# Attention on one core: the first tile of each pair exponentiated and masked in two column halves

### Which function is being tuned?

```python
def _attn_ref(q, k, v, tau):          # q, k, v: (4, 8, 576, 64) float32
    scores = scale * np.matmul(q, k.transpose(0, 1, 3, 2))
    thresh = np.max(scores, axis=-1, keepdims=True) - tau
    scores = np.where(scores >= thresh, scores, -1000000000.0)
    scores = scores - np.max(scores, axis=-1, keepdims=True)
    attn = np.exp(scores)
    attn = attn / (np.sum(attn, axis=-1, keepdims=True) + 1e-09)
    return np.matmul(attn, v)
...
# then: h = x @ w_in; g = h - tanh(h); x = g @ w_out     (2304 tokens, 512 -> 2048 -> 512)
# then: each token through the one expert of 8 that its gate picks
```

### What does the change do?

The first tile of each pair (a = 0) has its exponential made by two ScalarE instructions of 288 columns, each of which counts up a new semaphore, and its mask by two VectorE instructions, each of which waits for its half. Each half leaves its row sum in a column of its own; a third column holds the epsilon, and the sum over the last axis takes all three. The second tile is as before. There is one more memset at the start.

```diff
-        rowsum = sb1("rowsum", [P, TILES * ITERS, 2])
+        rowsum = sb1("rowsum", [P, TILES * ITERS, 3])
...
-            pool.memset(rowsum[:, :, :], EPS).then_inc(step_const, 1)
+            pool.memset(rowsum[:, :, 1:2], 0.0).then_inc(step_const, 1)
+            pool.memset(rowsum[:, :, 2:3], EPS).then_inc(step_const, 1)
...
-                act.activation(two(prob[r][:, a * SEQ:a * SEQ + SEQ]), score[a], ACT.Exp,
-                               bias=negmax[:, a, 0:1]).then_inc(exp_ready, 1)
+                tile = two(prob[r][:, a * SEQ:a * SEQ + SEQ])
+                if a == 1:
+                    act.activation(tile, score[a], ACT.Exp, bias=negmax[:, a, 0:1]).then_inc(exp_ready, 1)
+                else:
+                    for half in range(2):
+                        act.activation(tile[:, half, :], score[a][:, half, :], ACT.Exp, bias=negmax[:, a, 0:1]).then_inc(half_ready, 1)
...
-                n = TILES * it + 2 * g + a
-                dve.wait_ge(exp_ready, n + 1)
+                n, G = TILES * it + 2 * g + a, GROUPS * it + g
+                tile = two(prob[r][:, a * SEQ:a * SEQ + SEQ])
                 if a == 0:
-                    dve.wait_ge(thr_ready, GROUPS * it + g + 1)
-                tile = two(prob[r][:, a * SEQ:a * SEQ + SEQ])
-                dve.scalar_tensor_tensor(tile, score[a], thr[:, a:a + 1], tile,
-                                         ALU.is_ge, ALU.mult, accum_out=rowsum[:, columns(n, 1), 0]).then_inc(prob_ready, 1)
+                    dve.wait_ge(thr_ready, G + 1)
+                    for half in range(2):
+                        dve.wait_ge(half_ready, 2 * G + half + 1)
+                        last = dve.scalar_tensor_tensor(tile[:, half, :], score[a][:, half, :], thr[:, a:a + 1], tile[:, half, :],
+                                                        ALU.is_ge, ALU.mult, accum_out=rowsum[:, columns(n, 1), half])
+                else:
+                    dve.wait_ge(exp_ready, G + 1)
+                    last = dve.scalar_tensor_tensor(tile, score[a], thr[:, a:a + 1], tile,
+                                                    ALU.is_ge, ALU.mult, accum_out=rowsum[:, columns(n, 1), 0])
+                last.then_inc(prob_ready, 1)
```

More of the change, by code:

```diff
@@ L210, in build @@
         wouthi_rest = sem("wouthi_rest")
-        scores_ready, max_ready, thr_ready, exp_ready, prob_ready = sem("scores_ready"), sem("max_ready"), sem("thr_ready"), sem("exp_ready"), sem("prob_ready")
+        scores_ready, max_ready, thr_ready, half_ready, exp_ready, prob_ready = sem("scores_ready"), sem("max_ready"), sem("thr_ready"), sem("half_ready"), sem("exp_ready"), sem("prob_ready")
         q_scaled, qlow_ready, scale_step, first_split = sem("q_scaled"), sem("qlow_ready"), sem("scale_step"), sem("first_split")
@@ L467, in _ @@
             load_qk_hi(0, 0, 0)
-            PHASE1_CONST = 3 + 1 + 4 + 4 + 2
+            PHASE1_CONST = 3 + 1 + 4 + 4 + 2 + 1
             pool.memset(pad_rows[:, :], 0.0).then_inc(step_const, 1)
@@ L483, in _ @@
             for h in range(2):
-                pool.wait_ge(step_const, 10 + 2 * h)
+                pool.wait_ge(step_const, 11 + 2 * h)
                 for s in range(2):
```

### What does the profiler show before the change?

One profiled execution on the slowest core, in us unless ns is written; L12 is line 12 of the kernel. 1 busy time (PEld: TensorE's weight loads), 2 busy tenths in 40 slices (PEclk: granted clock), 3 DMA queues, 4 the chain that ended last, 5 costly groups with the idle time before them and its releaser, 6 DMA issues.

```text
span 1045.0 us, 20899 instructions
## 1 busy us (share of the span) xinstructions
PE 991.8 (95%) x6545; PEld 865.1 (83%) x6546; DVE 513.8 (49%) x1137; ACT 347.7 (33%) x651; POOL 456.4 (44%) x378
## 2 busy tenths in 40 slices
PE   4999999999999999999999999995699999999994
PEld 3888888888899899898898998995588888888883
DVE  4888888888846435335354354344122222322221
ACT  3777777777711211211211111111122222222220
POOL 4866977778302002113012021005585756647640
PEclk9999999999999999999999999998799999999998
DMA  7676467673453320300200200007898887887600
GB/s 246 225 244 205 160 219 234 238 232 97 110 180 85 111 61 1 86 7 30 61 0 30 60 0 30 1 1 286 267 393 268 256 277 249 252 268 245 233 32 20
DMA packets 62700, 156.73 MB, mean 150 GB/s; under 512 B 11070, under 2 KB 23486, under 8 KB 58432
## 3 DMA queue, kind: packets, MB, share of 16 engines
q1 hardware_dynamic: 42640, 79.30, 24.7%
q0 software_dynamic: 16992, 71.33, 19.1%
q10 hardware_dynamic: 3024, 5.53, 1.8%
HBM read 139.78 MB, written 17.66 MB: 151 GB/s over the span
## 4 chain that ended last, share of the span: by engine, by line
PE 89%; DMA 2%; issue 1%; DVE 1%; POOL 1%; ACT 0%; SPq 0%; DVEq 0%; POOLq 0%; ACTq 0%
PE psum L763 20%; PE psum L771 18%; PE psum L917 12%; PE psum L897 12%; PE psum L675 8%; PE psum L707 8%; PE psum L689 7%; PE psum L907 2%; PE psum L832 1%; PE psum L886 1%; DMA routed<-pad_rows 1%; PE psum L824 1%; DMA w_sb<-w_experts 1%; DMA routed<-rows,slot 0%; POOL w_sb L594 0%
## 5 line engine op out<-in xcount | busy, mean ns | idle before, releaser
L594 POOL TENSOR_TENSOR w_sb<-w_raw,w_sb 128x1024 f32 (+1 forms) x64 | 151.0, 2383 | 89.7 <-DMA w_sb<-w_experts 88.8
L1201 DVE TENSOR_TENSOR g<-psum,tanh 128x384 f32<-128x384 f32 x96 | 53.5, 557 | 210.8 <-ACT tanh L1006 210.7
L1006 ACT ACTIVATE tanh<-psum 128x384 f32<-128x384 f32 x96 | 47.2, 492 | 281.0 <-PE psum L763 281.0
L763 PE MATMUL psum<-x_hi,win_hi 128*128 128x384 f32 x384 | 132.5, 345 | 0.0
L763 PE MATMUL psum<-x_hi,win_lo 128*128 128x384 f32 x384 | 129.4, 337 | 0.0
L763 PE MATMUL psum<-x_lo,win_hi 128*128 128x384 f32 x384 | 129.1, 336 | 0.0
L897 PE MATMUL psum<-w_sb,xt_hi 128*128 x368 | 119.8, 407 | 1.8 <-DVE xt_lo L1348 1.8
L948 ACT ACTIVATE prob<-psum,negmax 128x576 f32<-128x576 f32 x144 | 101.1, 740 | 56.5 <-DVE negmax L1113 56.5
L1130 DVE SCALAR_TENSOR_TENSOR prob<-psum,thr,prob 128x576 f32<-128x576 f32 x144 | 112.0, 816 | 13.1 <-DVE thr L1121 6.0
L675 PE MATMUL psum<-klo,qst 128*128 128x288 f32 x320 | 102.0, 338 | 17.1 <-DVE qst L1165 12.8
L917 PE MATMUL psum<-w_sb,ht_hi 128*128 x368 | 115.7, 396 | 1.7 <-DVE ht_lo L1354 1.7
(11 more groups left out here) (153 smaller groups left out, 1723.3 us busy)
## 6 DMA issues: line engine op xcount, KB each, us to landing
w_raw<-w_experts SPq DMA_DIRECT2D x64, 512.0 KB, 4.9
w_sb<-w_experts POOLq DMA_DIRECT2D x32, 1024.0 KB, 9.1
raw<-qk SPq DMA_DIRECT2D x16, 640.0 KB, 4.5
khi<-qk POOLq DMA_DIRECT2D x16, 640.0 KB, 7.1
qst<-qk POOLq DMA_DIRECT2D x16, 576.0 KB, 9.3
xr<-routed ACTq DMA_DIRECT2D x21, 257.0 KB, 5.6
raw<-q_packed SPq DMA_DIRECT2D x16, 288.0 KB, 6.2
x_t<-xpair SPq DMA_DIRECT2D x16, 288.0 KB, 2.2
```

Of the source, the lines that this page charges most:

```text
L594: pool.tensor_tensor(w_sb[:, columns(o + EW, CH)], raw_part[:, n * CH:n * CH + CH], w_sb[:, columns(o, CH)], ALU.subtract).then_inc(wlo_re ...
L763: last = pe.matmul(hps[f % 2], w[:, o:o + P], x[:, c, :], start=c == 0 and n == 0, stop=c == DC - 1 and n == 2)
```

### What were the times without the change?

| | before |
|---|---|
| time, median of 3 | 1049.21 us |
| profiled execution: own time / span | 1046.58 us / 1045.0 us |
| PE busy | 991.8 us (95%) |
| DVE busy | 513.8 us (49%) |
| ACT busy | 347.7 us (33%) |
| masks (L1130), 144 | 112.0 us, mean 816 ns |
| row maxima (L1113), 144 | 104.5 us, mean 750 ns |
| exponentials (L948), 144 | 101.1 us, mean 740 ns |
| granted TensorE clock, mean | 0.984 |

### What happened to the run time?

Run time went up by 0.85%.

The changed kernel takes 1055.83 us (median of 9 runs, 1054.57 to 1062.99); the kernel before, run beside it, 1047.53 us. The ratio, taken over all runs, is 1.0085, interval 1.0065 to 1.0105: slower, clear of the noise. (The two medians alone give 1.0079, 8.3 us.) The profiled execution took 1056.52 us, its span 1054.9 us, against 1045.0 us before.

What follows compares the result with a forecast made beforehand. It took attention's loop through TensorE and VectorE as the bound: 0.19 + 0.02 less 0.12 is 0.09 us a pair, over 72 pairs 6.5 us, so about 1055.5 us, range 1049 to 1063.

Steps and rivals of the forecast that it cites:

- a loop through the first mask: Attention stage, first 290 us or so: mask frees score banks, next scores, two row maxima, threshold, mask again; little slack.
- nothing would be given back: Attention masks: the change takes no work away, and an earlier mask start returns at most about 0.05 us a pair.
- the gain of an earlier start: First mask starting at half an exponential: at most 3.3/60, about 0.05 us a pair, since masks waited little for exponentials.
- ScalarE's added start: ScalarE in attention: one more instruction start a pair, about 0.17 us, taken up by its idle time.
- The added work: VectorE, before the score banks' release: one more mask instruction and accumulator read, 0.15 to 0.23 us a pair, counted 0.19.
- a second mask half that comes late: VectorE's second mask half in attention comes a little late, adding 0.02 us a pair.
- The slack: VectorE waits 0.24 us a pair for scores; half, 0.12 us, counted as free, the rest latency in the loop.
- The other side: Attention: ScalarE sets the loop where masks wait, halves overlap, TensorE's queue hides the rest; 4 us back, 1045.5; faster 0.12.

### Why was the prediction right, and what in it was not?

**The main cause.** The changed kernel is 0.85% slower over all runs (the medians are 1055.83 and 1047.53 us) because each pair of score tiles runs through a loop with hardly any slack: first mask, TensorE's next scores, two row maxima, threshold, first mask. 54 of the 72 pairs stand in the kernel's hardware loop, and 8.56 of the 10.0 us that the profile shows are made there. The change lengthens it in two places. The added mask instruction costs 0.14 us: the first mask holds its place for 0.88 us where it was 0.75. And the idle time between threshold and mask rose from a mean of 0.204 to 0.244 us, as one more instruction, which carries the wait for the exponential half, now stands behind the wait for the threshold (0.208 us in mean from the instruction with the threshold's wait to the mask, 0.104 with the two waits exchanged). 54 pairs times 0.14 plus 0.04 are 9.7 us, against the 8.56 us that the profile shows over them. Four runs show it: with only the mask split the kernel took 1052.93 us; with only the exponential split 1051.32 us; with the full change and only the two waits exchanged 1050.96 us, so 4.2 thousandths of the 8.5 lost came back by that alone; with the mask in four parts 1085.90 us. The kernel before took about 1046.0 us beside each of them. (In 1085.90 about 14 us belong to two stops of VectorE whose cause is open.)

**That the change acts on a loop through the first mask: right, but that is not the only way round.** In these runs whatever moved the start or end of the first mask moved the pair. Splitting the exponential alone added 0.11 us of idle time in front of the mask, 5.9 us over 54 pairs, and the loop grew by 6.16 us. But with the second tile's mask split in place of the first's the kernel took 1050.61 us: VectorE's second mask, which runs beside TensorE's scores, is nearly as long a way, and work added to it costs 0.10 us a pair where work added to the first mask costs 0.12.

**That nothing would be given back: right in sum, wrong in reason.** The prediction capped the gain of an earlier start at 0.05 us a pair, from the 3.3 us that masks waited for exponentials. The gain is there and has that size: with the waits exchanged the idle time in front of the mask is 0.150 us, 0.054 less than before. In the change as made, the order of two waits used it up and took 0.04 more.

**ScalarE's added start, counted as free: right for this change only.** The two exponential halves end 0.89 us after their start where the whole takes 0.74. Here the first mask half needs only the first of them. Where the mask stayed whole and needed both, the kernel took 1051.32 us, against 1045.99 for the kernel before.

**The added work, 0.19 us a pair: right by two errors.** It was 0.15 for the instruction and half of the accumulator read's 0.083; a further 0.02 stood for a second mask half that comes late, which never did, as the halves follow each other after 0.44 us. The instruction costs 0.14 and the read nothing, since it lies under the next instruction; the 0.04 came from the order of the waits, which the prediction didn't have.

**The slack, 0.12 us a pair: this step failed.** The prediction took the 14.7 us that row maxima waited for scores in 60 pairs, 0.24 us each, and counted half as free. Most of it is latency inside the same loop. Worked out from the runs, 54 pairs take 1.0 to 1.2 us less than the mask's 0.14 and the change of idle time add up to (9.7 against 8.56 in the changed kernel, 5.9 against 4.88 with the mask alone split, 4.6 against 3.42 with the waits exchanged): the slack is 0.02 us a pair. The timeline says the same directly: of the 0.139 us that the first mask became longer, 0.119 arrive at the next threshold. So the net is 0.16 us a pair in the loop, where 0.09 was forecast.

**The time, 1055.5 us: right, and in part by luck.** By 0.16 us for the loop's pairs and 0.03 for those outside, the profiled span grew by 9.9 us, 0.94 of it where the loop is entered; the runs show 8.3 us between the medians. The forecast 6.5 us was added to a median of 1049.21, which nine runs put at 1047.53. The loss was undersized and the base oversized. (The prediction's own terms add up to 1055.7 us, which it gives as about 1055.5.)

**The other side, 1045.5 us, by the overlap of mask and exponential halves:** even with the waits in the better order the kernel took 1050.96 us, since the overlap gives 0.054 us and the instruction costs 0.14.

What stays open: the 0.94 us at the entry of the loop, seen in one profile (with the waits exchanged it was 0.27 us, and with the mask in four parts 1.11 us less than before), whether the wait or the register arithmetic in the one more instruction costs its time, and what stopped VectorE twice for about 5 us in the kernel with four mask parts.

### What carries over to other kernels?

The split for overlap paid its fixed cost in every pair; set such a cost against what the consumer really waited for the part that now comes earlier, here 0.05 us gained for 0.14 paid. An idle time of a few tenths of a microsecond between two engines of a closed loop can be latency and not slack, as 0.24 us a pair here held only 0.02 of slack: add up the loop's steps before counting any of it as free. Where two waits stand in front of one instruction of such a loop, try both orders: with the wait that was met last directly in front of the mask, the changed kernel took 1050.96 us in place of 1055.83. And look in the trace for the order that came out: in the kernel before, exchanging the two in the source left it as it was inside the loop (1045.68 against 1046.05 us).

### What did the runs show of the hardware that was not expected?

- One more VectorE register instruction that carries a wait already met, behind the wait that is met last, cost about 0.09 us (0.244 against 0.150 us from threshold to mask; 0.208 against 0.104 from the instruction that waits for the threshold). Outside the hardware loop, without register instructions, the idle time was 0.03 us where the wait that is met last rode on the mask, and 0.10 us where it was an instruction of its own in front of it.
- Two waits written in a row stood in the traces in the reverse order in all 18 pairs outside the loop (before, after and the two runs with exchanged waits) and in all 54 inside it for the kernel before with its waits exchanged: the second one first, as an instruction of its own of 21 ns, the first one on what followed. Inside the loop of before, of after and of the full change with its waits exchanged, where each rode on a register instruction, they stood as written. Exchanging them in the source of the kernel before left their order in the loop as it was, and the time too (1045.68 against 1046.05 us).
- A VectorE mask with a row sum cost 0.13 to 0.14 us beside its columns, in halves and in quarters (starts 0.74, 0.44 and 0.29 us apart for 576, 288 and 144 columns), and its accumulator read of 0.08 us cost nothing where another instruction followed at once (read and next mask both start at 188.84 us).
- With three more mask instructions a pair, VectorE stood still for 4.69 and 5.11 us at the head of two passes of the loop without any wait that the profile shows, which no other kernel here did.
